# A retention, gated-MLP and top-2 expert kernel on one core: router prefix sums, the order of expert 0, and the order of two copies

**Trace summary.** How to read it: one execution, slowest core, us unless ns; L and a number is a source line. 1 busy time by engine, 2 the same in 40 slices (tenths; PEclk the granted TensorE clock), 3 DMA queues, 4 the chain that set the end, 5 groups by cost and what they waited for, 6 DMA issues and landing times.

```text
span 1081.9 us, 15986 instructions
## 1 busy us (share of the span) xinstructions
PE 1051.1 (97%) x6360; PEld 971.2 (90%) x6360; DVE 391.7 (36%) x981; ACT 326.4 (30%) x547; POOL 157.8 (15%) x118
## 2 busy tenths in 40 slices
PE   7999999999999999999999889999999999999994
PEld 7999997998998998998998778989898989898993
DVE  5897440330330330330333425625243434334320
ACT  0111331521521511511514224424342333333320
POOL 2332810020020020020020211020202011111111
PEclk9999999999999999999999999999999999999998
DMA  9885795010010020020035136073625354442402
GB/s 304 277 306 195 250 363 187 1 61 29 0 67 21 0 79 9 0 88 0 2 111 211 61 87 214 13 205 116 171 84 147 107 140 114 127 127 40 108 12 38
DMA packets 53605, 120.89 MB, mean 112 GB/s; under 512 B 6128, under 2 KB 10480, under 8 KB 53552
## 3 DMA queue, kind: packets, MB, share of 16 engines
q1 hardware_dynamic: 37152, 73.59, 20.5%
q0 software_dynamic: 14096, 41.84, 14.5%
q10 hardware_dynamic: 2304, 4.72, 1.1%
HBM read 77.76 MB, written 42.38 MB: 111 GB/s over the span
## 4 chain that ended last, share of the span: by engine, by line
PE 93%; DMA 3%; DVE 1%; issue 1%; ACT 1%; SPq 0%; POOL 0%; DVEq 0%; POOLq 0%; ACTq 0%
PE bank L475 27%; PE bank L477 26%; PE bank L476 26%; PE bank L495 3%; PE bank L524 2%; PE bank L668 2%; PE bank L566 1%; DMA x_raw<-xT_scratch 1%; PE bank L537 1%; PE bank L508 1%; DMA xT_scratch<-xo 1%; PE bank L497 1%; PE bank L558 1%; DMA k_in<-kT 1%; DMA result<-y_out,idx 0%
## 5 line engine op out<-in xcount | busy, mean ns | idle before, releaser
L974 DVE TENSOR_TENSOR h_raw<-bank,sig 128x384 f32<-128x384 f32 x72 | 40.0, 557 | 273.0 <-PE bank L477 273.0
L1405 POOL DMA_INDIRECT result<-y_out,idx x40 | 62.2, 1554 | 391.4 <-ACT y_out L904 289.4
L475 PE MATMUL bank<-x_hi,wv_hi 128*128 128x384 f32 x288 | 96.4, 335 | 1.4 <-DVE h_raw L974 1.4
L475 PE MATMUL bank<-x_hi,wg_hi 128*128 128x384 f32 x288 | 97.7, 339 | 0.0
L477 PE MATMUL bank<-x_hi,wg_lo 128*128 128x384 f32 x288 | 96.4, 335 | 0.0
L476 PE MATMUL bank<-x_lo,wg_hi 128*128 128x384 f32 x288 | 96.4, 335 | 0.0
L477 PE MATMUL bank<-x_hi,wv_lo 128*128 128x384 f32 x288 | 96.3, 334 | 0.0
L476 PE MATMUL bank<-x_lo,wv_hi 128*128 128x384 f32 x288 | 96.2, 334 | 0.0
L1390 POOL DMA_INDIRECT rows_scratch<-yt,slot_i x36 | 36.4, 1011 | 404.6 <-DVE slot_i L1126 395.5
L475 PE MATMUL bank<-xa_hi,w_hi 128*128 128x384 f32 x256 | 86.2, 337 | 2.8 <-DVE ha_lo L1186 2.8
L838 ACT ACTIVATE sig<-bank 128x384 f32<-128x384 f32 x72 | 35.4, 492 | 171.3 <-PE bank L477 171.2
(11 more groups left out here) (169 smaller groups left out, 2167.0 us busy)
## 6 DMA issues: line engine op xcount, KB each, us to landing
w_in<-w SPq DMA_DIRECT2D x16, 1024.0 KB, 6.4
w_raw<-w SPq DMA_DIRECT2D x32, 512.0 KB, 7.3
rows_scratch<-yt POOLq DMA_DIRECT2D x8, 1290.0 KB, 16.5
row_in<-rows_scratch SPq DMA_DIRECT2D x40, 258.0 KB, 2.8
result<-zeros POOLq DMA_DIRECT2D x1, 4864.0 KB, 42.0
q_in<-qT SPq DMA_DIRECT2D x16, 288.0 KB, 3.3
k_in<-kT SPq DMA_DIRECT2D x16, 288.0 KB, 4.1
xT_scratch<-xo ACTq DMA_DIRECT2D x16, 288.0 KB, 5.4
```

The lines of the kernel that those rows point to most:

```text
L475: pe.matmul(o, a_hi, b_hi, start=first, stop=False)
L974: return dve.tensor_tensor(o, a, b, op)
L1405: pool.indirect_dma_start(out, bass.IndirectOffsetOnAxis(ap=idx[:, n:n + 1], axis=0), y_out[n % 3][:, :], None, compute_op=ALU.add,).then_ ...
```

**Old kernel.**

| what | value |
|---|---|
| three runs, median | 1082.32 us (1081.96 to 1085.19) |
| the profiled execution | 1083.77 us, its span 1081.9 us |
| PE busy | 1051.1 us, 97% of the span |
| DVE, ACT, POOL busy | 391.7, 326.4, 157.8 us |
| mean granted TensorE clock | 0.993 of full |
| chain that ended last | PE 93%, DMA 3%, DVE 1%, issue 1%, ACT 1% |
| ACT's `relu` of 384 columns; DVE's rest of it | 0.49; 0.56 us |
| `y_weigh`; four casts of w1 together; their rests; `xt_rest` | 0.69; 3.90; 4.62; 0.69 us |
| SP's load of a tile's rows, issue to landing (median of 40) | 2.8 us |
| PE busy from 600 to 700 us | 91.59 of 100 us, clock 0.98 |

**Computes.**

```python
# 1: retention, 8 heads of 64
ret = (q @ k.T) / sqrt(64) * gamma ** (i - j)   # 0 above the diagonal
x = concat_heads(ret @ v)                       # 2304 x 512
# 2: gated MLP, 1536 hidden
x = (sigmoid(x @ w_gate) * (x @ w_val)) @ w_out
# 3: 8 experts of 1024 hidden, noisy top 2
noisy = x @ r_gate + log1p(exp(x @ r_noise)) * noise
top2 = indices of the two largest noisy per token
w = softmax over those two
out[token] = sum over its two experts e of w_e * relu(x @ w1[e]) @ w2[e]
```

**Patch.** It has four parts. First, `positions` becomes two matmuls of 24 columns: DVE writes the sums over earlier tiles into `msum[:, 1, :]` and `msum[:, 2, :]` right after `picked` (with a new semaphore), ones times all of `msum` gives the first product, the triangle the second. One add is left after step 5. Second, `yT_copy(c, 0)` stands before `x_round` on ACT. Third, in expert 0's part 0 the casts and rests of w2 come behind `relu` and `relu_rest` of blocks 3 to 6, the second relu comes earlier, and `positions` comes after block 3. Fourth, `down(0, 2)` is cut into three pieces of 3, 3 and 2 steps (of 3 matmuls each): between `turn_x(0,3)` and `turn_x(0,4)`, after `turn_x(0,4)`, and after `up(0,1,7)`; ACT's `y_weigh(0, 1)` and `y_weigh(0, 2)` move accordingly.

```diff
@@ positions
-                pe.wait_ge(router_step, LINKS * c + 1)
-                for j in range(TJ):
-                    pe.matmul(ROUTE[:, POS + E * j:POS + E * j + E], ones, msum[:, :],
-                              start=(j == 0), stop=False, skip_group_check=True)
-                pe.wait_ge(picks_ready, c + 1)
-                for j in range(TJ - 1):
-                    for to in range(j + 1, TJ):
-                        pe.matmul(ROUTE[:, POS + E * to:POS + E * to + E], ones, picked[:, j, :],
-                                  start=False, stop=False, skip_group_check=True)
+                pe.wait_ge(prefix_ready, c + 1)
+                pe.matmul(ROUTE[:, POS:POS + TJ * E], ones, msum[:, :, :].rearrange("p j e -> p (j e)"),
+                          start=True, stop=False)
                 pe.matmul(ROUTE[:, POS:POS + TJ * E], tri, picked[:, :, :].rearrange("p j e -> p (j e)"),
@@ tensor engine, expert 0
-                if f == 4:
+                if f == 3:
                     positions(c)
             down(0, 0)
             counts()
             down(0, 1)
-            down(0, 2)
             turn_x(0, 3)
+            down(0, 2, ks=range(3))
             turn_x(0, 4)
+            down(0, 2, ks=range(3, 6))
             for f in range(EB):
                 up(0, 1, f)
                 if f in (2, 4, 6):
                     turn_x(1, f // 2 - 1)
+            down(0, 2, ks=range(6, EB))
@@ scalar engine, every chunk
                 y_copy(c, 0)
+                yT_copy(c, 0)
                 if not last:
                     x_round(1 if first else prev + 2)
-                yT_copy(c, 0)
@@ scalar engine, expert 0 (w2_round(0, 0) and (0, 1) leave the last chunk)
             router(c, 0)
-            w2_round(0, 2)
             relu(0, 0, 0)
             router(c, 1)
-            w2_round(0, 3)
+            relu(0, 0, 1)
             router(c, 2)
-            for f in range(1, EB):
+            for f in range(2, EB):
                 relu(0, 0, f)
-            for t in range(2):
-                y_weigh(0, t)
+                if f in (3, 4, 5, 6):
+                    w2_round(0, f - 3)
+            y_weigh(0, 0)
             xt_round(0, 3)
-            y_weigh(0, 2)
+            y_weigh(0, 1)
             xt_round(0, 4)
             for f in range(EB):
                 relu(0, 1, f)
...
+            y_weigh(0, 2)
@@ vector engine, router
                 if step == 3:
                     tt(picked[:, :, :], onehot[:, 0, :, :], onehot[:, 1, :, :], ALU.add).then_inc(picks_ready, 1)
+                    dve.wait_ge(picks_ready, c + 1)
+                    link(tt(msum[:, 1, :], msum[:, 0, :], picked[:, 0, :], ALU.add))
+                    tt(msum[:, 2, :], msum[:, 1, :], picked[:, 1, :], ALU.add).then_inc(prefix_ready, 1)
...
-                    for j in range(TJ):
-                        link(tt(msum[:, :], msum[:, :], picked[:, j, :], ALU.add))
+                    link(tt(msum[:, 0, :], msum[:, 2, :], picked[:, 2, :], ALU.add))
@@ vector engine, expert 0 (w2_rest(0, 0) and (0, 1) leave the place before the router)
             router(c, 0, at, er_last)
-            w2_rest(0, 2)
             router(c, 1, at, er_last)
             relu_rest(0, 0, 0)
             for step in (2, 3):
                 router(c, step, at, er_last)
-            w2_rest(0, 3)
+            relu_rest(0, 0, 1)
             router(c, 4, at, er_last)
-            relu_rest(0, 0, 1)
-            relu_rest(0, 0, 2)
             router(c, 5, at, er_last)
-            for f in range(3, EB):
+            for f in range(2, EB):
                 relu_rest(0, 0, f)
+                if f in (3, 4, 5, 6):
+                    w2_rest(0, f - 3)
```

More of the change, by code:

```diff
@@ L117, in program @@
         tokf = keep.place("tokf", [P, TJ])
-        msum = keep.place("msum", [P, E])
+        msum = keep.place("msum", [P, TJ, E])
         a_low = Region(0, 4 * KIB)
@@ L260, in program @@
         picks_ready = sem("picks_ready")
+        prefix_ready = sem("prefix_ready")
         pos_ready = sem("pos_ready")
@@ L303, in program @@
         over_done = sem("over_done")
-        LINKS = 20
+        LINKS = 19
         COUNT = 4 * 2 * E + TJ * E
@@ L572, in positions @@
                 ones, tri = cst[:, C_ONE:C_ONE + P], cst[:, C_TRI:C_TRI + P]
-                pe.wait_ge(router_step, LINKS * c + 1)
-                for j in range(TJ):
-                    pe.matmul(ROUTE[:, POS + E * j:POS + E * j + E], ones, msum[:, :],
-                              start=(j == 0), stop=False, skip_group_check=True)
-                pe.wait_ge(picks_ready, c + 1)
-                for j in range(TJ - 1):
-                    for to in range(j + 1, TJ):
-                        pe.matmul(ROUTE[:, POS + E * to:POS + E * to + E], ones, picked[:, j, :],
-                                  start=False, stop=False, skip_group_check=True)
+                pe.wait_ge(prefix_ready, c + 1)
+                pe.matmul(ROUTE[:, POS:POS + TJ * E], ones, msum[:, :, :].rearrange("p j e -> p (j e)"),
+                          start=True, stop=False)
                 pe.matmul(ROUTE[:, POS:POS + TJ * E], tri, picked[:, :, :].rearrange("p j e -> p (j e)"),
-                          start=False, stop=True, skip_group_check=True).then_inc(pos_ready, 1)
+                          start=False, stop=True).then_inc(pos_ready, 1)
             def gate(c, f):
@@ L687, in up, with down @@
                     mm.then_inc(hid_ready, 1)
-            def down(e, t, halfway=None):
+            def down(e, t, halfway=None, ks=range(EB)):
                 n = TE * e + t
@@ L696, in down @@
                 pe.wait_ge(ht_lo_ready, 2 * EB * e + (EB if t < 3 else 2 * EB))
-                for k in range(EB):
+                for k in ks:
                     if t == 0 and k % 2 == 0:
@@ L703, in down @@
                              k == 0, k == EB - 1)
-                mm.then_inc(yc_ready, 1)
+                if EB - 1 in ks:
+                    mm.then_inc(yc_ready, 1)
             def filled():
@@ L708, in filled @@
                 pe.wait_ge(sig_ready, FB * NCH)
-                pe.matmul(XT[:, 0:E], cst[:, C_ONE:C_ONE + P], msum[:, :], start=True, stop=True
+                pe.matmul(XT[:, 0:E], cst[:, C_ONE:C_ONE + P], msum[:, 0, :], start=True, stop=True
                           ).then_inc(fill_ready, 1)
@@ L713, in counts @@
                 pe.wait_ge(router_step, LINKS * NCH)
-                pe.matmul(ROUTE[:, COUNT:COUNT + E], cst[:, C_ONE:C_ONE + P], msum[:, :], start=True, stop=True
+                pe.matmul(ROUTE[:, COUNT:COUNT + E], cst[:, C_ONE:C_ONE + P], msum[:, 0, :], start=True, stop=True
                           ).then_inc(count_ready, 1)
@@ L1191, in _ @@
                 dve.wait_ge(xo_stored[i], DMA_AHEAD + 16 * UNITS // 2)
-            dve.memset(msum[:, :], 0.0)
+            dve.memset(msum[:, 0, :], 0.0)
             dve.tensor_copy(tokf[:, :], cst[:, C_TOK:C_TOK + TJ])
```

4 lines of the change are left out of this document (removed).

**Effect.** The edit saved 1.6% of the run time.

The changed kernel took 1067.4 us in the median of 4 runs (1066.59 to 1071.68), the kernel before 1083.76 us in the median of 4 beside it (1081.96 to 1092.39). The ratio is 0.9837 with a 95% interval of 0.9804 to 0.987. A second series gave 1067.67 against 1083.8 us, ratio 0.9848 (0.9827 to 0.9869). So the kernel is about 16 us faster. The profiled execution took 1067.01 us, its span 1065.2 against 1081.9 us.

A forecast was written before the change was run, and what follows sets the result against it. PE, busy 97% of the span, bounds the kernel: only less work, fewer waits or a higher clock help. 6.2 + 1.3 + 3.3 + 3.3 + 1.5 + 1.2 - 0.1 = 16.7 us off 1082.32 gives 1065.6, range 1062.8 to 1070.0.

The forecast's parts named there:

- (a): `positions`, six times: two 24-column products replace seven products, 1.04 us less each, 6.2 us in all.
- The range's low end, 2.4: Rival for `positions`, chance 0.12: the four wide records cost their whole length, saving 2.4 us instead of 6.2.
- its high end, 6.5: `positions`: four wide records at the first six records' pitch cost 0.39 us, and 6.5 us go.
- The 62 ns: Sequencer's work a matmul in `positions`; by it alone ten records fewer save 0.62 us a chunk, 3.7 us in all.
- (b): Chunk 0's first logits: with the yT copy ahead of x, 1.3 us of PE's wait go; other chunks 0.
- (c): Part 0 of expert 0: both PE waits for `relu_rest` go, 3.3 us; the last w2 rest adds 0.1 back.
- The tightest place of the change: Block 5 of part 0: `relu_rest` 2 ready at 603.5 against 604.1, slack 0.6 us; new-wait rival, chance 0.08.
- (d): The two turns of expert 0: pieces of `down(0, 2)` cover both waits, 3.3 us, bounds 2.7 and 3.6.
- (e): Clock behind the two turns: no fall to half speed, 1.5 us, bounds 0 and 1.5; rival that it falls, 0.07.
- (f): Ahead of `down(0,3)`: six matmuls of `down(0,2)` cover the wait, 1.2 us, bounds 0.9 and 1.2; nothing new waited for.
- (g): Tile 3's rows land at 616.8, turned at 622.9: six us of slack, 0 us; slower rival if late, chance 0.02.

The follow-up runs named there:

- six wide: The whole change, with the 24-column product of ones with `msum` made six times over in `positions`; 1072.92 us, executed once.
- Bare turns: The whole change, but six steps of `down(0, 2)` stand ahead of both turns, with nothing between the turns; median 1071.43 us of 4 runs.
- positions: The kernel before with only the two 24-column products in `positions` and the prefix sums on VectorE; median 1079.46 us, ratio 0.9937.
- yT: The kernel before with only `yT_copy(c, 0)` put ahead of `x_round`; median 1083.55 us, ratio 0.998.
- part 0: The kernel before with only expert 0's first part in the new order, `positions` still seven products but after block 3; median 1080.2 us, ratio 0.9944.
- turns: The kernel before with only `down(0, 2)` cut into three pieces around the turns and ahead of `down(0, 3)`; median 1081.54 us, ratio 0.9944.
- part 0 undone: The whole change, but expert 0's first part in the old order, with two-product `positions` behind block 4; median 1072.47 us of 4 runs.
- one bare turn: The whole change, but `turn_x(0,3)` and `turn_x(0,4)` stand together behind the first three steps of `down(0, 2)`; median 1068.8 us of 4 runs.
- no waits: The whole change, with `down(0, 0)` waiting for each `relu_rest` separately and expert 1's first tile casts and rests one relu earlier; medians 1067.36 and 1064.58 us.
- xo moved: The no waits kernel with the two attention output buffers moved, so VectorE waits for their stores ahead of block 9, not block 0; median 1062.36 us.

**Why the prediction was right.**

The forecast was 1065.6 us (1062.8 to 1070.0), faster with 0.97; measured were 1067.4 and 1067.67. The profiled span was put at 1065.2 and was 1065.2. That match is luck in part: PE gained 17.6 us where I had 16.7, and 0.9 went in the tail.

(a) was 6.2 us and is 6 x 1.12 = 6.7. The mechanism is the one stated: six wide shows that a record costs the same with 8 and 24 columns. The size was short by 0.5 because the first two records behind a long matmul take 0.13 us together, not 0.22. The range's low end, 2.4, is ruled out, and its high end, 6.5, was passed. The 62 ns that the prediction took from the Trainium skill ("TensorE: Matmul & The Clock Gate", section "Step-by-step: what each phase is for") stands there for matmuls that the sequencer decodes in microcode, a condition that the prediction left out; no term rests on it.

(b) was 1.3 and is 1.3. It is read in the traces; the runs of that part alone (0.9955 to 1.0005) could not have shown it.

(c) was 3.3 less 0.1, and is 4.5 - 1.1 = 3.4. The tightest place of the change, `relu_rest` 2 behind step 5, held, and the wait ahead of `down(0,0)` kept its 1.2 us.

(d), (e) and (f) were 3.3 + 1.5 + 1.2 - 0.1 = 5.9, and are 5.9. Bare turns confirms (d) and (e) together (4.6 for 4.8).

The weak step is (e). I tied the fall to the two waits of (d) and wrote that after the single wait of 2.61 us no fall follows. That was true of the one execution that I had. Seven profiles have the long wait of part 0, the pair of bare turns, or both (before, positions, yT, part 0, turns, bare turns, part 0 undone), and each has exactly one fall in expert 0: behind the long wait in four of the five that have it, and otherwise behind the turns. Seven profiles have neither (the change twice, six wide, one bare turn, no waits twice, xo moved), and none has a fall there. So in the profiles what was recovered is one fall an execution. Its price by starts was 1.4 to 4.7 us in part 0 and 1.5 behind the turns, so the bound of 1.5 us on (e) was too low for the kernel before.

The runs without a profile have only a mean granted clock, and it parts the two kinds of fall. In the profiled executions it is 0.994 or 0.995 with no fall ahead of the last matmul, 0.993 with one of 3.4 us, and 0.989 or 0.990 with one of 10.2 us. Of the 79 executions recorded with a clock whose kernel has the long wait of part 0, 23 are at 0.990 or below (14 of 47 of before, among them that of 1093.89 us at 0.986); of the 43 without it none is, the ten of part 0 alone included. The mean does not say where in the kernel the clock fell, but this speaks for the long falls going with the wait of part 0. Short ones are harder to tell, as one step of the last digit is all that marks them: bare turns has 0.993 four times, while turns alone has 0.994 to 0.996 in four of eight. So covering the turns alone gives the fall back in about half of the executions, and both parts together are what kept it out of every profile. Not all scatter is the clock's: the change's run of 1071.68 us has 0.994, and what made it 4 us longer is open.

That the clock's price varies between executions of one kernel stood in my text only as a sentence from the Trainium skill ("TensorE: Matmul & The Clock Gate", section on the HAM clock gate), without a chance of its own. On this point the runs agree with it: the same kernel, turns alone, has mean clocks from 0.986 to 0.996.

(g) held with less to spare than I said. I had 11.9 us from step 5 to SP's load and 6 us of slack. After, step 5 begins at 594.67 and the load is issued at 608.18, 13.5 us. With the 3.1 us that such a load takes there (median), the rows were there 4.1 us ahead of the turn at 615.42. The six scatters took 2.2 us longer (9.5 us from the start of the first to the end of the last, against 7.3), and the load came 2.5 us behind the last one instead of 3.1. The last section says what held the scatters.

In (f) "nothing new is waited for" fails by 0.2 us: in the profile after, expert 1's first w2 cast waits 1.5 us for its DMA (0.4 before) and a later `relu_rest` is late by that. The load of the next w1, released by the rests of expert 1's w1, now starts 5.5 us ahead of the w2 load instead of 6.5; that the two compete is argued and not shown.

Last, the difference to the median, 1067.4 for 1065.6, is 1.8 us. I subtracted the gain from the low median of three runs, 1082.32; the later series of before have 1083.76 to 1085.54. The ratio of the forecast, 0.9846, lies between the two measured ones.

**What to carry to other kernels.**

Small plain-f32 products cost by their number: put their columns side by side and let an idle VectorE form the sums, provided they are ready one block ahead. Where an accumulation into a spare bank can be left open, its steps are filler that can be cut to the length of each round trip (here 2.0, 2.0 and 1.4 us). A wait of TensorE can cost its own length plus a fall of the clock, which comes in some executions only (the shortest wait here with a fall behind it was 1.3 us, and most of that length had none); so judge such an edit by the starts within a stretch and by the mean clock and the spread of the runs, and take all waits of a neighbourhood together.

**What the runs showed of the hardware.**

The granted clock fell to 1.2 GHz behind waits of 1.3 (once), 2.6, 2.9 and 3.0 us, and behind two of 1.5 and 1.4 us one after the other. It did not behind twelve waits for `h_raw` of 1.0 to 1.7 us in chunk 0, one each in as many profiles, nor behind another wait of 1.3 us at the yT copy (part 0 alone), the single one of 1.5 us at a turn, or the 2.6 us of the kernel before, so the length of a wait alone does not decide. It stayed down for 3.4 us in seven cases and for 10.2 us in two, both in part 0, with PE busy all along (but for the first 0.4 us in part 0 undone): a stream of matmuls at half clock did not bring it back at once.

POOL's six scatters at the end of the router take longer when DVE's rests of w2 run beside them. POOL's timeline after:

```profile
597.51 0.98 POOL L1386 DMA_INDIRECT rows_scratch<-yt,slot_i  x1 [0.31 <-issue]
598.80 1.48 POOL L1386 DMA_INDIRECT rows_scratch<-yt,slot_i  x1 [0.30 <-issue]
600.59 1.77 POOL L1386 DMA_INDIRECT rows_scratch<-yt,slot_i  x1 [0.30 <-issue]
602.66 1.78 POOL L1386 DMA_INDIRECT rows_scratch<-yt,slot_i  x1 [0.30 <-issue]
```

and DVE's, whose operation takes two operands from SBUF:

```profile
598.22 1.23 DVE L971 TENSOR_TENSOR w_lo<-w_raw,w_hi 128x1024 fp32r<-128x1024 f32 x1
...
600.30 1.23 DVE L971 TENSOR_TENSOR w_lo<-w_raw,w_hi 128x1024 fp32r<-128x1024 f32 x1 [0.38 <-ACT w_hi L876]
...
602.38 1.23 DVE L971 TENSOR_TENSOR w_lo<-w_raw,w_hi 128x1024 fp32r<-128x1024 f32 x1 [0.38 <-ACT w_hi L876]
```

The three scatters that begin inside a rest take 1.48 to 1.78 us instead of 0.96 to 0.99, 2.1 us in all. The other three here, which begin outside a rest, and all six in before, where no rest of w2 runs beside them, stay at 0.96 to 0.99. The Trainium skill, "SBUF — State Buffer", section "SBUF: two separate sides", says that a VectorE operation with two SBUF inputs and a GpSimd operation that reads SBUF share a port pair as an exclusive lock, held for the whole instruction by whoever starts first. In one direction the trace agrees: the scatter at 600.59 is longer by 0.8 us, and the rest that began at 600.30 had 0.9 us to go. In the other it does not: the rest at 598.22 began inside the scatter of 597.51 to 598.49 and took 1.23 us like the others. So the lock is argued from the page; the runs show the longer scatters.

The time from the last matmul to the end of the span varied between 14.2 and 15.5 us over the profiles. The last of POOL's adds there stands behind the landing of the one before (in the profile after, the last two do), and none of these edits touches it.
